# One product moved ahead of two sets of transposes, with a bank and two waits changed to suit

## The diff under test

Unit 1's first product, `product(0, 1, 0)`, stands behind the transposes of step 4 and ahead of those of steps 5 and 6, where it stood behind all three. Step 5 is transposed into bank 4 in place of bank 3. The product so waits for the last early copy of queries out of bank 3 in place of step 5's copy out of it; the first keys-times-values of batch 2, in banks 4 and 5, waits for step 5's copy out of bank 4. The queue of loads waits for three finished products, where it waited for two, before it stores the sums of unit 0, loads unit 2 and loads the queries of batch 2.

```diff
         def x_banks(s):
             if s < LATE:
-                return (3,) if s == LATE - 2 else (7,)
+                return (4,) if s == LATE - 2 else (7,)
...
                 if not before:
-                    eng.wait_ge(qT_ready, LATE)
+                    eng.wait_ge(x_ready, LATE - 1)
                     eng.wait_ge(normed_ready, LATE)
...
-            sp.wait_ge(product_done, 2)
+            sp.wait_ge(product_done, 3)
             spill_sums(0)
             load_unit(2)
...
-                    if x_banks(s) == q_banks(LATE - 1):
-                        pe.wait_ge(qT_ready, LATE)
+                    if s == LATE - 2:
+                        pe.wait_ge(qT_ready, s + 1)
...
                     if u == 1:
-                        pe.wait_ge(x_ready, LATE - 1)
+                        pe.wait_ge(qT_ready, LATE)
...
             transpose_x(4)
+            product(0, 1, 0)
             transpose_x(5)
             transpose_x(6)
-            product(0, 1, 0)
             keys_times_values(2, 0)
             product(0, 0, 3)
```

## The computation

```python
def _attn_ref(q, k, v, g_norm):            # 4 batches, 8 heads, 576 rows, 64 columns
    kv = np.einsum('bhsd,bhse->bhde', k, v)
    out = np.einsum('bhsd,bhde->bhse', q, kv)
    rms = np.sqrt(np.mean(out * out, axis=-1, keepdims=True) + 1e-06)
    return (out / rms * g_norm).astype(np.float32)

def reference(...):
    x = attn_out.transpose(0, 2, 1, 3).reshape(B * S, H * D)      # 2304 tokens x 512
    x = ((x @ w_a) * (x @ w_b)) @ w_out                           # d_ff = 1536
    return (sigmoid(x @ w_gate) * (x @ w_val)) @ w_out2
```

## Baseline

| | |
|---|---|
| time, median of 3 (all) | 870.55 us (869.78, 870.55, 874.77) |
| the profiled execution | 869.93 us, span 868.1 us |
| TensorE matmul busy | 852.8 us, 98% of the span |
| VectorE busy | 663.4 us, 76% |
| ScalarE busy | 518.7 us, 60% |
| chain that ended last | TensorE 92%, DMA 3%, VectorE 2%, issue 1%, SyncE's queue 1%, ScalarE 1% |
| DMA | 191.43 MB, 221 GB/s in the mean |
| granted TensorE clock | 0.999 |

### One profiled run, no edit

The page is one execution under the profiler, slowest core; times in us unless marked ns, Lnnn a source line. Parts: engine busy times, 40 slices in busy tenths (PEclk is TensorE's granted clock), DMA queues, the critical chain, the costliest instruction groups (busy, mean ns, idle before and its releaser), DMA issues.

```text
span 868.1 us, 17032 instructions
## 1 busy us (share of the span) xinstructions
PE 852.8 (98%) x6167; PEld 836.8 (96%) x6167; DVE 663.4 (76%) x1276; ACT 518.7 (60%) x1037; POOL 13.8 (2%) x54
## 2 busy tenths in 40 slices
PE   7999999999999999999999999999999999999998
PEld 4889989999999999999999999999999999999998
DVE  4878798855887895999986989895667885676673
ACT  5856665444666565766575565574656674656453
POOL 1100000000000000000000000000000000000000
PEclk9999999999999999999999999999999999999999
DMA  9783269894778881898982445785345685446286
GB/s 344 234 317 104 99 215 324 301 325 144 249 260 294 298 282 49 286 355 312 322 279 96 145 162 189 226 298 140 130 154 211 201 297 159 146 146 230 64 244 191
DMA packets 96519, 191.43 MB, mean 221 GB/s; under 512 B 6836, under 2 KB 47028, under 8 KB 96436
## 3 DMA queue, kind: packets, MB, share of 16 engines
q1 hardware_dynamic: 96356, 190.28, 65.0%
q10 hardware_dynamic: 80, 0.07, 0.0%
HBM read 147.85 MB, written 42.47 MB: 219 GB/s over the span
## 4 chain that ended last, share of the span: by engine, by line
PE 92%; DMA 3%; DVE 2%; issue 1%; SPq 1%; ACT 1%; POOL 0%; DVEq 0%; ACTq 0%; POOLq 0%
PE psum L1100 57%; PE psum L1190 16%; PE psum L1188 10%; PE psum L1136 5%; DMA wo<-wo_dram 2%; PE psum L962 1%; PE psum L1020 1%; PE psum L981 1%; DMA wo_dram<-wo 1%; PE psum L1044 1%; DMA q_in<-in_q_dram 1%; PE psum L1005 1%; SPq L682 0%; DVE normed L1666 0%; DVE w_lo L1746 0%
## 5 line engine op out<-in xcount | busy, mean ns | idle before, releaser
L1100 PE MATMUL psum<-x_hi,w_hi 128*128 128x384 f32 x1008 | 340.9, 338 | 0.4 <-ACT psum L1400 0.4
L1100 PE MATMUL psum<-x_hi,w_lo 128*128 128x384 f32 x1008 | 338.2, 336 | 0.0
L1100 PE MATMUL psum<-x_lo,w_hi 128*128 128x384 f32 x1008 | 337.8, 335 | 0.0
L1100 PEld LDWEIGHTS psum<-x_hi,w_hi 128*128 128x128 f32 x1008 | 189.3, 188 | 4.5 <-ACT psum L1400 1.3
L1100 PEld LDWEIGHTS psum<-x_lo,w_hi 128*128 128x128 f32 x1008 | 189.5, 188 | 0.0
L1100 PEld LDWEIGHTS psum<-x_hi,w_lo 128*128 128x128 f32 x1008 | 189.3, 188 | 0.0
L1451 ACT ACTIVATE h_parts<-h 128x384 fp32r<-128x384 f32 x188 | 96.8, 522 | 78.8 <-PE psum L1190 37.7
L1746 DVE TENSOR_TENSOR w_lo<-s_raw,w_hi 128x512 fp32r<-128x512 f32 x144 | 98.9, 688 | 52.5 <-ACT w_hi L1346 52.3
L1190 PE MATMUL psum<-wo,h_parts 128*128 128x256 f32 x1134 | 136.5, 283 | 0.0
L1190 PEld LDWEIGHTS psum<-wo,h_parts 128*128 128x128 f32 x1134 | 136.4, 192 | 0.0
L1746 DVE TENSOR_TENSOR w_lo<-w_raw,w_hi 128x512 fp32r<-128x512 f32 (+1 forms) x144 | 79.7, 553 | 64.9 <-ACT w_hi L1346 64.8
(11 more groups left out here) (103 smaller groups left out, 773.2 us busy)
## 6 DMA issues: line engine op xcount, KB each, us to landing
wo<-wo_sums_dram SPq DMA_DIRECT2D x60, 512.0 KB, 4.6
wo<-wo_dram SPq DMA_DIRECT2D x57, 512.0 KB, 5.4
s_raw<-s_dram SPq DMA_DIRECT2D x48, 512.0 KB, 5.1
s_dram<-s_raw SPq DMA_DIRECT2D x24, 512.0 KB, 3.5
wo_dram<-wo SPq DMA_DIRECT2D x24, 512.0 KB, 7.2
w_raw<-in_moe_w_a_dram SPq DMA_DIRECT2D x18, 512.0 KB, 3.9
w_raw<-in_moe_w_b_dram SPq DMA_DIRECT2D x18, 512.0 KB, 4.5
wo_sums_dram<-wo SPq DMA_DIRECT2D x9, 1024.0 KB, 7.9
```

What stands on the lines that cost most here:

```text
L1100: last = pe.matmul(to[:, 0:HT], w[:, u % 2, at, c, :], xx[:, i, c, :], start=(OPENS[i] and c == 0 and n_pass == 0), stop=(c == 1 and n_pas ...
```

## Timing with the edit

About level: a run takes 0.49% more time than it did.

| | before | after |
|---|---|---|
| time, median | 870.55 us (868.96 to 874.77) | 874.63 us (873.49 to 876.46) |
| profiled execution | 869.93 us, span 868.1 us | 874.03 us, span 872.2 us |
| copy of unit 1's first product into its second bank (ScalarE, L1400) | 47.96 us | 52.10 us |
| ratio after to before | | 1.0049, 95% interval 1.0039 to 1.0059 |

What follows compares the result with a forecast made beforehand. TensorE was taken to bound the kernel from 33 us on; 1.25 us behind the transposes goes, keys-times-values start 1.1 us earlier, and about 0.9 us reaches the end: 869.6 us, range 867.9 to 871.2.

Steps and rivals of the forecast that it cites:

- The hole in front of steps 5 and 6: TensorE idle 1.00 us before step 5 and 0.18 us before step 6; filling it starts keys-times-values 1.1 us earlier, about 34.2.
- The step that failed: From the third product to the kernel's end: about 0.9 us of the gain should arrive, TensorE being full behind it.
- The third product: Unit 1's third product, before at 39.07, comes to about 37.95 as the first x_lo difference ends; perhaps a tenth or two lost.
- The held loads: Loads go out some 1.2 us later, about 36.9 for unit 2, land at 43, before the first read at 48.54.
- The strongest way to the other side: Later loads crowd those behind them; TensorE waits for weights or queries, ending about 872 us; no separate chance given.

## Afterwards

### Why the prediction was wrong

Forecast was 869.6 us, about 0.9 us faster; measured was 874.63 against 870.55, 4.1 us slower, above the stated range of 867.9 to 871.2.

**The main cause.** TensorE ran out of instructions. Its program comes in packets of 16,384 bytes, 256 instructions each, and in this stretch of short matmuls it uses one up in 5 to 8 us (6.2 us from 38.37 to 44.53 in the kernel before). With the product moved ahead, the packet that holds the last matmul of step 7's attention began 7.15 us after TensorE had entered the packet before it, against 3.74 us in the kernel before, and TensorE stood 3.44 us inside a loop that has no wait. That the packet is what it stood for is read from four kernels that stop at this matmul for 0.96 us or more: their packets began anywhere from 42.47 to 45.82 us, and TensorE went on 2.25 to 2.39 us after each. Behind the stop its granted clock was at half for 3.4 us. Together that put unit 1's copy 4.14 us behind, and the span ended 4.1 us behind. The Trainium skill, in "Runtime: NRT & Kernel Launch", section "Instruction fetch mechanics", has the blocks of 16 KiB and 256 instructions and calls the cost of crossing from one to the next mostly hidden; the size agrees with this trace, the hiding does not: 0.55 and 3.44 us show.

**Which part of the change did it.** The two together: the moved product, and loads that move just when the packet should come. With the loads held for three products and the product left where it was, the kernel took 870.52 us (ratio 1.0000). With the product moved and the loads held for two products, as in the kernel before, it took 871.62 us (ratio 1.0020): the second product to finish is now the moved one, so the loads went out about 4 us earlier than in the changed kernel, and the stop at the attention was 0.13 us. The hold for three put the loads back into the stretch. With the product moved and the loads sent out, by another wait, when the kernel before sent them, the kernel took 874.38 us, with a stop of 3.16 us at the same matmul; so the moved product makes the whole loss when the loads lie there. With the loads held back for five products there was no stop (871.52 us), and with only the queries' 1.15 MB taken out of the stretch it was 0.96 us. With the product moved, no placing of the loads that was tried beat the kernel before.

**Point by point.**

- The hole in front of steps 5 and 6 would be filled and the next keys-times-values would start at about 34.2 us, 1.1 us earlier: right. They started at 34.19 against 35.33.
- The step that failed: "About 0.9 us should reach the end, since TensorE is full behind it." A TensorE that is full can still be fed only as fast as its instructions come. Of the 1.14 us, 0.33 was left at the third product (38.74 against 39.07), because TensorE reached the end of its packet sooner and stood there, which cost 0.78 us by the starts of the matmuls; then came the stop of 3.44 us. The kernel before was at this edge already: its attention has a hole of 0.10 us marked "issue" at the same matmul, and an earlier keys-times-values stands for 0.27 us inside its loop, 2.28 us after a packet of 16,384 bytes began (23.34 to 25.62). The prediction says nothing of either. From the chain of waits of the kernel before:

```profile
25.10 0.25 PE psum L981 x2
25.36 0.27 issue
25.62 1.27 PE psum L981 x67
```

- The third product would come at about 37.95 us, just when an x_lo difference is over: wrong by 0.8 us, and not for the difference, since the pair of them ran from 36.99 to 38.82 as before (37.00 to 38.83), and the first, half of that, was over at about 37.9. The stop for instructions, 0.78 us, set it.
- The held loads would do no harm, since unit 2's weights are there long before their first read: right for the weights, which landed 4.9 us after issue, and with the product left in place the hold cost nothing. With the product moved it did harm: 874.63 us with the loads held for three products, 871.62 with them held for two. The prediction asked only who reads the loads, not what else comes through the DMA while they move.
- The strongest way to the other side, a wait for weights or queries at about 872 us: the side was right, the mechanism not. No wait for data opened at that place; it was a wait for code, and the clock behind it was not priced at all.

**What stays open.** Why the packet began 7.15 us after the boundary with the product moved (7.02 with the loads out as before), and 3.74 us in the kernel before, although loads were moving in all three. In the two long cases 2.18 and 2.13 MB of data went ahead of it, in the kernel before 1.08. But the amount of data does not put the delays in order: with the loads held for four products it was 4.99 us with 0.60 MB, with the loads held for two 3.72 us with 1.15 MB. The records do not tell which DMA engine carries a packet, nor when it was asked for. Nor is it shown in full why the kernels with the moved product and the loads well before or after the packet are still no faster than the kernel before (ratios 1.0009 to 1.0020). Their traces have one hole each that is as large as the gain or larger: 1.39 us in the keys-times-values with the loads held for two products, 1.23 us at the attention with four, and 2.04 us at batch 3's keys with five, which waited for their late loads. Whether these holes stand in each execution is not shown. The gain itself exists in part: with five products held, unit 1's copy came 0.78 us earlier than before.

### What to carry to other kernels

Where TensorE's instructions are short (transposes, 64x64 matmuls), count them: 256 filled a packet here. In these kernels 256 instructions were 5 to 8 us of work, and the first instruction of the next packet could run some 4 to 9.5 us after the boundary, an estimate from the delays of 1.60 to 7.15 us and the 2.4 us behind a packet's start. Where the two are that close, filling a hole in front of such a stretch can only move the wait to the next boundary. A hole marked "issue" in the middle of a loop without waits, even one of 0.1 us, is worth a look at the instruction queue and at what the DMA moves then; where the program does wait, look at the landing of the loads first. And a stop of some microseconds is to be priced with the half clock that may follow it: here 1.1 us on top of 3.0.

### What the runs showed of the hardware

- A packet of 16,384 bytes of instructions took 0.9 to 1.4 us to move, and TensorE ran its first instruction 2.25 to 2.52 us after the packet's start wherever it stood waiting or nearly so for it (42.11 to 44.53, 45.16 to 47.55, 44.25 to 46.60, 41.16 to 43.68).
- Even with no data moving, the packet began 3.45 us after the boundary (37.72 to 41.16, product moved, loads held for five products); in the kernel before with its loads held for three products, with 0.44 MB moving ahead of it, it was 1.60 us (39.27 to 40.87). So the delay is not the data's alone.
- The granted clock fell to half for 3.4 us after the stop of 3.44 us, for 6.8 us at that of 3.16 us (from 47.0 us, while TensorE still stood; it went on at 48.07), and for 3.4 us after the holes of 2.04 and 1.88 us at batch 3's keys; after the stops of 0.96 and 1.23 us at the attention and the hole of 1.39 us in the keys-times-values it stayed full.
